# Second MLP: the reciprocal on VectorE instead of Ln, Exp and a Newton step, with the work around it placed anew

### What does this kernel compute?

```python
def _moe2_ref(x, w_in, w_out, a, b):
    h = x @ w_in
    h2 = h * h
    h3 = h2 * h
    P = a[0] + a[1] * h + a[2] * h2 + a[3] * h3
    Q = 1.0 + np.abs(b[0]) * np.abs(h) + np.abs(b[1]) * h2
    g = P / (Q + 1e-06)
    return (g @ w_out).astype(np.float32)
```

### What was edited?

The denominator becomes 1 + 1e-6 + |h| (|b0| + |b1| |h|): ScalarE makes |h| and the bracket, GpSimd their product, ScalarE adds the constant. VectorE takes the reciprocal of it with one instruction. The numerator becomes ((a3 h + a2) h + a1) h + a0: ScalarE makes the first bracket, VectorE the two next products with h from PSUM, and its last operation adds a0 and multiplies by the inverse. The high part of g is cast on ScalarE and the low part subtracted on GpSimd. The PSUM bank of h is free once the numerator's second product is done.

```diff
 # GpSimd
-                pool.wait_ge(r_parts, s + 1)
-                pool.tensor_tensor(u, u, h2, ALU.mult).then_inc(r_num, 1)
-                pool.wait_ge(r_num, s + 1)
-                pool.tensor_tensor(u, u, w, ALU.add).then_inc(r_numer, 1)
+            def denominator(c, f):
+                s = c * FT + f
+                pool.wait_ge(r_slope, s + 1)
+                pool.tensor_tensor(el_q[:, f % 4], el_a[:, f % 2], el_v[:, f % 2], ALU.mult).then_inc(r_den, 1)
+            def low_g(c, f):
+                s = c * FT + f
+                pool.wait_ge(r_hi, s + 1)
+                pool.tensor_tensor(g_lo[:, f % NG], el_q[:, f % 4], g_hi[:, f % NG].bitcast(F32),
+                                   ALU.subtract).then_inc(r_ready, 1)
+            def rational_step(c, f, first=False):
+                denominator(c, f)
+                ...  # low_g of the step before
 # ScalarE
-                act.activation(el_h2[:, f % 2], h, ACT.Square)
-                act.activation(el_q[:, f % 4], h, ACT.Abs, scale=ab_rows[:, 4:5])
-                act.activation(el_u[:, f % 4], h, ACT.Identity, bias=a_neg[:, 2:3], scale=a_neg[:, 3:4])
-                act.activation(el_w[:, f % 2], h, ACT.Identity, bias=a_neg[:, 0:1],
-                               scale=a_neg[:, 1:2]).then_inc(r_parts, 1)
+                act.activation(ah, h, ACT.Abs).then_inc(r_abs, 1)
+                act.wait_ge(r_abs, s + 1)
+                act.activation(v, ah, ACT.Identity, bias=ab_abs[:, 0:1], scale=ab_abs[:, 1:2]).then_inc(r_slope, 1)
+                ...
+                act.activation(u, h, ACT.Identity, bias=ab_rows[:, 2:3], scale=ab_rows[:, 3:4]).then_inc(r_line, 1)
-                act.wait_ge(q_done, s + 1)
-                act.activation(r, el_q[:, f % 4], ACT.Ln, bias=DENOM).then_inc(r_log, 1)
-                act.wait_ge(r_log, s + 1)
-                act.activation(r, r, ACT.Exp, scale=-1.0).then_inc(r_seed, 1)
+            def high_g(c, f):
+                s = c * FT + f
+                act.wait_ge(r_made, s + 1)
+                act.wait_ge(g_used, CHUNKS * FT + s - NG + 1)
+                act.activation(g_hi[:, f % NG], el_q[:, f % 4], ACT.Copy).then_inc(r_hi, 1)
             def rational_step(c, f, first=False):
                 rational_parts(c, f)
                 if f > 0:
-                    inverse_seed(c, f - 1)
+                    high_g(c, f - 1)
                 ...
+                act.wait_ge(r_den, s + 1)
+                act.activation(el_q[:, f % 4], el_q[:, f % 4], ACT.Identity, bias=DENOM).then_inc(r_sum, 1)
 # VectorE: denominator() and quotient(), with L789, L798, L801, L805, L808 and L810, go; in their place
+            def rational(c, f):
+                ...
+                dve.wait_ge(r_line, s + 1)
+                dve.tensor_tensor(p, h, u, ALU.mult).then_inc(r_square, 1)
+                dve.wait_ge(r_square, s + 1)
+                dve.scalar_tensor_tensor(out=p, in0=p, scalar=ab_rows[:, 1:2], in1=h, op0=ALU.add,
+                                         op1=ALU.mult).then_inc(r_cubic, 1)
+                dve.wait_ge(r_sum, s + 1)
+                dve.reciprocal(r, q).then_inc(r_inverse, 1)
+                dve.wait_ge(r_cubic, s + 1)
+                dve.wait_ge(r_inverse, s + 1)
+                dve.scalar_tensor_tensor(out=q, in0=p, scalar=ab_rows[:, 0:1], in1=r, op0=ALU.add,
+                                         op1=ALU.mult).then_inc(r_made, 1)
 # TensorE, first_product and second_product
-                if layer or not isinstance(c, int) or c > 0 or f >= 4:
+                if layer and (not isinstance(c, int) or c > 0 or f >= 4):
+                    pe.wait_ge(r_cubic, c * FT + f - 3)
+                elif layer or not isinstance(c, int) or c > 0 or f >= 4:
                     pe.wait_ge(g_ready, s - 3)
-                pe.wait_ge(g_ready, s + 1)
+                if layer:
+                    pe.wait_ge(r_ready, c * FT + f + 1)
+                else:
+                    pe.wait_ge(g_ready, s + 1)
```

More of the change, by code:

```diff
@@ L58, in clustered_attention_and_two_mlps @@
         ab_abs = sb(whole, "ab_abs", [P, 2])
-        a_neg = sb(whole, "a_neg", [P, 4])
         att = ExitStack()
@@ L105, in clustered_attention_and_two_mlps @@
         g_lo = sb(mlp, "g_lo", [P, NG, HALF], F32R)
-        el_h2 = sb(mlp, "el_h2", [P, 2, HALF])
-        el_w = sb(mlp, "el_w", [P, 2, HALF])
+        el_a = sb(mlp, "el_a", [P, 2, HALF])
+        el_v = sb(mlp, "el_v", [P, 2, HALF])
+        el_p = sb(mlp, "el_p", [P, 2, HALF])
         el_q = sb(mlp, "el_q", [P, 4, HALF])
@@ L131, in clustered_attention_and_two_mlps @@
         out_stored = sem("out_stored")
-        q_done = sem("q_done")
-        r_seed = sem("r_seed")
-        r_log = sem("r_log")
         m_hi_done = sem("m_hi_done")
@@ L177, in clustered_attention_and_two_mlps @@
         h_log = sem("h_log")
[L178 to L181, removed]
+        r_abs = sem("r_abs")
+        r_slope = sem("r_slope")
+        r_line = sem("r_line")
+        r_den = sem("r_den")
+        r_square = sem("r_square")
+        r_cubic = sem("r_cubic")
+        r_sum = sem("r_sum")
+        r_inverse = sem("r_inverse")
+        r_made = sem("r_made")
+        r_hi = sem("r_hi")
+        r_ready = sem("r_ready")
         g_chain = sem("g_chain")
@@ L392, in _ @@
                     low_second(i - MLAG)
-            def numerator(c, f):
+            def denominator(c, f):
                 s = c * FT + f
-                h2, u, w = el_h2[:, f % 2], el_u[:, f % 4], el_w[:, f % 2]
-                pool.wait_ge(r_parts, s + 1)
-                pool.tensor_tensor(u, u, h2, ALU.mult).then_inc(r_num, 1)
-                pool.wait_ge(r_num, s + 1)
-                pool.tensor_tensor(u, u, w, ALU.add).then_inc(r_numer, 1)
+                pool.wait_ge(r_slope, s + 1)
[7 more added lines that the diff above has]
+                denominator(c, f)
+                if f > 0:
+                    low_g(c, f - 1)
+                elif not first:
+                    low_g(c - 1, FT - 1)
             for f in range(FT):
@@ L405, in _ @@
                     low_second(FT - MLAG + f)
-                numerator(0, f)
+                rational_step(0, f, first=True)
             with pool.Fori(1, CHUNKS) as c:
                 for f in range(FT):
-                    numerator(c, f)
+                    rational_step(c, f)
+            low_g(CHUNKS - 1, FT - 1)
         @block.scalar
@@ L559, in rational_parts @@
                 h = bank_h(f)
+                ah, v, u = el_a[:, f % 2], el_v[:, f % 2], el_u[:, f % 4]
                 act.wait_ge(h_ready, CHUNKS * FT + s + 1)
                 if f >= 2 or not isinstance(c, int) or c > 0:
-                    act.wait_ge(q_done, s - 1)
-                    act.wait_ge(r_numer, s - 1)
-                act.wait_ge(g_ready, CHUNKS * FT + s - 3)
-                act.activation(el_h2[:, f % 2], h, ACT.Square)
-                act.activation(el_q[:, f % 4], h, ACT.Abs, scale=ab_rows[:, 4:5])
-                act.activation(el_u[:, f % 4], h, ACT.Identity, bias=a_neg[:, 2:3], scale=a_neg[:, 3:4])
-                act.activation(el_w[:, f % 2], h, ACT.Identity, bias=a_neg[:, 0:1],
-                               scale=a_neg[:, 1:2]).then_inc(r_parts, 1)
-            def inverse_seed(c, f):
-                s = c * FT + f
-                r = el_r[:, f % 2]
-                act.wait_ge(q_done, s + 1)
-                if f >= 2 or not isinstance(c, int) or c > 0:
-                    act.wait_ge(g_ready, CHUNKS * FT + s - 1)
-                act.activation(r, el_q[:, f % 4], ACT.Ln, bias=DENOM).then_inc(r_log, 1)
-                act.wait_ge(r_log, s + 1)
-                act.activation(r, r, ACT.Exp, scale=-1.0).then_inc(r_seed, 1)
+                    act.wait_ge(r_den, s - 1)
+                act.activation(ah, h, ACT.Abs).then_inc(r_abs, 1)
+                act.wait_ge(r_abs, s + 1)
+                act.activation(v, ah, ACT.Identity, bias=ab_abs[:, 0:1], scale=ab_abs[:, 1:2]).then_inc(r_slope, 1)
+                if f >= 4 or not isinstance(c, int) or c > 0:
+                    act.wait_ge(r_square, s - 3)
+                act.activation(u, h, ACT.Identity, bias=ab_rows[:, 2:3], scale=ab_rows[:, 3:4]).then_inc(r_line, 1)
+            def high_g(c, f):
+                s = c * FT + f
+                act.wait_ge(r_made, s + 1)
+                act.wait_ge(g_used, CHUNKS * FT + s - NG + 1)
+                act.activation(g_hi[:, f % NG], el_q[:, f % 4], ACT.Copy).then_inc(r_hi, 1)
             def rational_step(c, f, first=False):
@@ L584, in rational_step @@
                 if f > 0:
-                    inverse_seed(c, f - 1)
+                    high_g(c, f - 1)
                 elif not first:
-                    inverse_seed(c - 1, FT - 1)
+                    high_g(c - 1, FT - 1)
+                s = c * FT + f
+                act.wait_ge(r_den, s + 1)
```

(21 more changed lines are left out.)

### What did one profiled run look like?

One profiled execution on the slowest core, in us unless ns is written; L12 is line 12 of the kernel. 1 busy time (PEld: TensorE's weight loads), 2 busy tenths in 40 slices (PEclk: granted clock), 3 DMA queues, 4 the chain that ended last, 5 costly groups with the idle time before them and its releaser, 6 DMA issues.

```text
span 907.2 us, 14024 instructions
## 1 busy us (share of the span) xinstructions
PE 860.8 (95%) x4369; PEld 687.4 (76%) x4369; DVE 616.7 (68%) x1095; ACT 476.0 (52%) x957; POOL 397.3 (44%) x348
## 2 busy tenths in 40 slices
PE   3899999999999999999999999998998998999996
PEld 1555555555555579999999999987787887887785
DVE  3657667577675546343343355479999999999998
ACT  2555646556565533344343343365665666666663
POOL 1657667566575559000000026675444444444442
PEclk9899999999999999999999999999999999999999
DMA  7354344643544114000000014410000000000000
GB/s 186 79 139 101 89 121 98 156 100 88 133 94 115 56 39 124 1 1 1 1 0 0 0 53 132 116 48 0 1 1 36 0 1 35 0 0 35 0 0 35
DMA packets 24465, 50.26 MB, mean 55 GB/s; under 512 B 3952, under 2 KB 6000, under 8 KB 24432
## 3 DMA queue, kind: packets, MB, share of 16 engines
q1 hardware_dynamic: 24432, 49.86, 21.3%
HBM read 26.25 MB, written 3.15 MB: 32 GB/s over the span
## 4 chain that ended last, share of the span: by engine, by line
PE 64%; DVE 28%; issue 6%; ACT 1%; DVEq 1%; DMA 0%; SPq 0%; POOL 0%; ACTq 0%
PE bank_o L919 15%; PE bank_s L1013 15%; PE bank_t L905 8%; PE bank_t L987 8%; PE bank_o L987 8%; PE bank_s L892 8%; DVE g_hi L808 6%; DVE el_q L805 4%; DVE el_q L801 4%; DVE el_q L789 4%; DVE el_q L798 4%; DVE g_lo L810 2%; DVE stage L831 1%; PE bank_t L862 1%; PE bank_t L881 1%
## 5 line engine op out<-in xcount | busy, mean ns | idle before, releaser
L331 POOL TENSOR_TENSOR probs<-probs,row_inv 128x768 f32<-128x768 f32 x96 | 141.4, 1473 | 127.4 <-DVE row_inv L671 126.7
L919 PE MATMUL bank_o<-probsT,v_sb 128*64 128x384 f32 x384 | 145.1, 502 | 0.0
L399 POOL TENSOR_TENSOR el_u<-el_u,el_h 128x384 f32<-128x384 f32 x64 | 67.3, 1051 | 149.9 <-ACT el_w L568 149.9
L678 DVE COPY probsT<-bank_t 128x384 f32<-128x384 f32 x96 | 53.4, 556 | 95.8 <-PE bank_t L905 94.4
L905 PEld LDWEIGHTS bank_t<-ident,probs 128*128 128x128 f32 x576 | 62.3, 142 | 59.7 <-issue 52.0
L379 POOL TENSOR_TENSOR win_lo<-stage,win_hi 128x512 fp32r<-128x512 f32 x16 | 21.3, 1332 | 192.7 <-DVE win_hi L755 192.7
L1013 PE MATMUL bank_s<-wout_hi,g_hi 128*128 128x512 f32 x192 | 82.2, 428 | 23.9 <-DVE g_lo L810 16.5
L461 ACT ACTIVATE probs<-bank_s,neg_max 128x768 f32<-128x768 f32 x96 | 86.1, 897 | 31.8 <-DVE neg_max L658 31.8
L658 DVE TENSOR_REDUCE neg_max<-bank_s 128x1 f32<-128x768 f32 x96 | 91.5, 954 | 15.4 <-PE bank_s L892 11.5
L892 PE MATMUL bank_s<-k_op,q_op 80*128 80x384 f32 (+1 forms) x384 | 94.2, 369 | 4.7 <-DMA k_op<-clT 3.9
L919 PEld LDWEIGHTS bank_o<-probsT,v_sb 128*64 128x64 f32 x384 | 45.2, 137 | 61.8 <-issue 61.6
(11 more groups left out here) (108 smaller groups left out, 1875.5 us busy)
## 6 DMA issues: line engine op xcount, KB each, us to landing
stage<-in_w SPq DMA_DIRECT2D x32, 256.0 KB, 2.9
stage<-in_m SPq DMA_DIRECT2D x32, 256.0 KB, 2.7
q_op<-q_hi SPq DMA_DIRECT2D x16, 384.0 KB, 4.2
k_op<-k_hi SPq DMA_DIRECT2D x32, 192.0 KB, 4.6
raw_q<-in_qT SPq DMA_DIRECT2D x8, 384.0 KB, 3.3
raw_k<-in_kT SPq DMA_DIRECT2D x8, 384.0 KB, 3.9
v_sb<-in_v SPq DMA_DIRECT2D x16, 192.0 KB, 2.4
q_op<-q_lo SPq DMA_DIRECT2D x16, 192.0 KB, 4.5
```

Of the source, the lines that this page charges most:

```text
L331: pool.tensor_tensor(probs[:, t % 4], probs[:, t % 4], row_inv[:, t % 4:t % 4 + 1].broadcast_to([P, S]), ALU.mult).then_inc(normed, 1)
L399: pool.tensor_tensor(u, u, h2, ALU.mult).then_inc(r_num, 1)
L678: dve.tensor_copy(probsT[:, n % 2, QT // 2:QT, (t % 3) * P:(t % 3 + 1) * P], bank_t[:, 1, 0:HALF].rearrange("p (j q) -> p j q", q=P)).then ...
L919: last = pe.matmul(bank_o[row:row + D, half, 0:HALF], v_sb[:, h, j, :], probsT[:, n % 2, j, :], start=(j == 0), stop=(j == QT - 1))
```

### What were the times without the change?

| what | value |
|---|---|
| time, median of 3 runs | 909.29 us (907.67 to 911.31) |
| span of the profiled execution | 907.2 us |
| PE busy | 860.8 us (95%) |
| PE weight loads busy | 687.4 us (76%) |
| DVE busy | 616.7 us (68%) |
| ACT busy | 476.0 us (52%) |
| POOL busy | 397.3 us (44%) |
| DVE busy from 700 to 900 us | 190.30 us of 200.00 |
| PE, ACT, POOL busy from 700 to 900 us | 185.55, 126.37, 87.10 us |
| granted TensorE clock from 700 to 900 us | 1.00 |

### Did it help?

New time over old: 1.0032, so close to no change.

| | before | after |
|---|---|---|
| median of 20 runs | 909.42 us | 912.43 us |
| lowest to highest | 905.99 to 913.17 us | 908.74 to 916.08 us |
| span of the profiled execution | 907.2 us | 914.3 us |

The ratio is 1.0032, with a 95% interval of 1.002 to 1.0045: a little slower, where 899 us had been forecast. The profiled execution after the change was the slowest of its 20, at 916.08 us.

What follows compares the result with a forecast made beforehand. VectorE was taken to set the second MLP's pace: a step of 1.85 + 2.5 + 0.07 = 4.42 us saves 0.19 us, 12 us over 64 steps, less 1 or 2 us at the end. Forecast 899 us, range 885 to 944.

Steps and rivals of the forecast that it cites:

- The reciprocal: VectorE's reciprocal of 384 elements in each second-MLP step: estimated at 2.5 us, with break-even at 2.7 us.
- two bounds from rows of one element: For VectorE's reciprocal of 384 elements: 0.56 us if its extra 10 ns are fixed, 4.4 us if paid for each element.
- The rival of eight cycles for each element: In VectorE's reciprocal, a divider holds each element eight cycles: reciprocal 3.2 us, step 5.12 us, kernel 942 us; chance 0.35.
- The light operations and the step: VectorE in the second MLP: three light operations take 1.85 us; the step becomes 4.42 us, 0.19 us less.
- GpSimd's subtraction: Beside VectorE's step: it meets only light operations, without the stretching that made a 0.36 us cast 1.01 us.
- Over 64 steps 12 us go: VectorE's steps in the second MLP: the 0.19 us saved in each adds up to 12 us over all 64.
- "1 or 2 us" for the longer last chain: At the kernel's end: the last step's longer chain gives back 1 or 2 us of the saving.

### Why was the prediction wrong?

The prediction said 899 us; the changed kernel took 912.43 us, 1.0032 of the kernel before (1.002 to 1.0045).

**What cancelled the gain.** Besides the arithmetic the diff moved VectorE's drain, the three copies that empty the PSUM banks of a finished chunk's output, from between two parts of its work on blocks 2 and 1 to behind all of block 2, two blocks later. At each of three chunk starts TensorE stood still for 5.8 us waiting for it, 17.3 us in all against 4.3 us before, and then ran at a granted clock of 0.50 for about 5 us, which left VectorE idle for 3.1 to 3.4 us. With the three chunk drains moved one block forward and nothing else changed, the kernel took 900.3 us, 0.9891 of the kernel before. That run shows it outright: the new arithmetic saves time, and the drain's place took all of it and a little more.

**The reciprocal: right.** It was put at 2.5 us for 384 elements, the middle between two bounds from rows of one element; it measured 2.547 us. That the middle was hit is luck, as nothing pointed to it. The rival of eight cycles for each element, 3.2 us and 942 us in all, did not come. From 153 ns for one element to 2547 ns for 384, a further element costs 6.25 ns, some six times the 1.0 ns of a copy (684 ns for 512 elements, 557 ns for 384). The Trainium skill, "VectorE: DVE Perf Modes", section "Walkthrough: the 8-slice pipeline in each mode", gives the divider a repeat count of 8; as a count of cycles for each element the trace does not bear it out, and the measurement decides.

**The light operations and the step: right in kind, a little high.** Three light operations were to take 1.85 us and the step 4.42 us, 0.19 us less than the 4.61 us before. The step took 4.30 us, 0.31 us less; the two operations that read h from PSUM took 0.55 and 0.61 us. What had been 1.0 us for a cast, next to GpSimd, is off VectorE. GpSimd's subtraction was expected to meet these light operations only; it ran beside the second of them and the reciprocal, and neither took longer for it.

**"Over 64 steps 12 us go": the step that failed.** A step's saving was multiplied by 64 as if the steps hung together as before. The sum had no term for TensorE's wait for the drain at a chunk start, although that wait, 4.3 us, stood in the row that gave TensorE's idle time; VectorE's four operations were looked at in the diff, and the drain's new place among them was not. By the measured step 16 x 0.31 = 5.0 us should have gone in a chunk; 0.9 us went (75.6 to 74.7 us). With the drain one block earlier a chunk takes 70.9 us, and 4.7 of the 5.0 us are there.

**The forecast would not have held with the drain in place either, but for luck.** The 900.3 us with the early drain lie close to 899 us because two errors cancel. A step saved 0.31 us and not 0.19 us, which over 64 steps would be 20 us and not 12. But in the traces only the two chunks in the middle saved their 4.7 us. The first took 1.6 us more (79.1 against 77.5 us), and the last, counted from the making of its first block of g to the end of the kernel, 1.8 us less (74.5 against 76.3 us).

**The size of the clock's part.** Filler matmuls in place of TensorE's idle time held the granted clock at 1.00 and brought the kernel to 904.4 us, 0.9927 of the kernel before, with the drain as late as in the diff. A chunk took 72.4 us: 2.3 of the 3.8 us lost in a chunk are the clock's. The Trainium skill, "TensorE: Matmul & The Clock Gate", section "Wait — 56ns, not 53.3ns?", has 512-column matmuls 426.7 ns apart at 1.2 GHz and 215.7 ns at 2.4 GHz; the trace has 0.43 us behind the stop, which agrees, and 0.23 us elsewhere, a little more.

**"1 or 2 us" for the longer last chain: a little small.** From the start of the VectorE operation that makes the last block of g to the end it was 7.3 us before (899.94 to 907.2) and is 9.8 us after (904.48 to 914.3), 2.6 us more. The last cast and subtraction moved to slower engines, and TensorE did its last nine matmuls at 0.43 us each. With the early drain, where these matmuls started 0.23 us apart, the same stretch took 8.0 us (890.24 to 898.2). The old kernel had another saving there that the sum left out: its last step on VectorE took 2.7 us in place of 4.6, with no denominator in between and GpSimd idle; the new one's took 4.3 us like all others.

**The converse.** The kernel before, with its drains put two quotients later and its arithmetic untouched, took 943.13 us, 1.0365 of itself. So the late drain costs time without the new arithmetic too.

**Still open.** The first chunk gained nothing. Moving the first MLP's last drain forward as well gave 899.34 us, within the noise of 900.3 us, though TensorE's stop there fell from 9.9 to 3.0 us; the first chunk took 77.7 us in its trace. The steps there take 6.6 us, with the reciprocal waiting for a sum that waits for GpSimd, and GpSimd for a weight piece. The order of those queues was not varied. The drain was tried one block earlier only: what it would give right behind block 0, nearest to its old place, is not known; with it behind block 1 TensorE still waits 7.3 us for it in all.

### What carries over to other kernels?

When a diff rewrites the inner loop of one engine, look first for what else that engine does between the steps and where it ends up: here three copies of 1.9 us in all, put two blocks later, took back all that a shorter step had given. Multiply a saving per step only by the steps whose order is unchanged. Price a long stop of TensorE with the half clock behind it, which here cost more than the stop (about 2.3 against 1.5 us in a chunk).

### What did the runs show of the hardware?

VectorE's reciprocal of 128x384 f32 took 2547 ns on average and 2544 to 2553 ns in all 64 cases, beside GpSimd's operations (from 801.01 us) as with GpSimd idle (from 696.42 us). On 128x1 it took 153 ns: 6.25 ns for each further element.

Some VectorE operations from SBUF to SBUF took longer when GpSimd worked: before the change, the same cast of 128x384 took 0.36 us with GpSimd idle (at 688.14 us) and 1.0 us beside it (at 803.88 us). An operation with one operand in PSUM (L808) did not: 0.61 or 0.62 us in all 64 cases, with GpSimd's subtraction beside most of it (at 800.48 us) as with GpSimd idle (at 695.89 us).

After TensorE stood still for 5.8 us the granted clock was 0.50 for about 5 us, at all three chunk starts. Shorter stops did not always lower it: with the early drain it was 1.00 behind a stop of 1.4 us, 0.70 in a stretch of 3 us behind one of 3.2 us, and 0.59 in one behind 2.8 us. VectorE, which sets the pace, lost 3.1 to 3.4 us behind each long stop and nothing behind the short ones.
